# A second dense layer whose first tile is computed among the first layer's last outputs

**Trace summary.** One profiled execution on the slowest core, in us unless ns is written; L12 is line 12 of the kernel. 1 busy time (PEld: TensorE's weight loads), 2 busy tenths in 40 slices (PEclk: granted clock), 3 DMA queues, 4 the chain that ended last, 5 costly groups with the idle time before them and its releaser, 6 DMA issues. The chain is left out here.

```text
span 887.6 us, 13240 instructions
## 1 busy us (share of the span) xinstructions
PE 856.8 (97%) x4896; PEld 755.3 (85%) x4896; DVE 491.8 (55%) x1025; ACT 313.3 (35%) x564; POOL 259.9 (29%) x371
## 2 busy tenths in 40 slices
PE   3899999999999999999999999999988999999997
PEld 2799999999888888888888889999986888888886
DVE  6566666666547865433443343443846556556653
ACT  3455555555432223222322232232233322322322
POOL 6356666665559992000000000000600000000000
PEclk9999999999999999999999999999998999999999
DMA  7967575756403332000000000000210000000000
GB/s 171 163 132 162 122 160 124 166 119 142 115 12 98 108 104 60 1 1 1 0 1 1 1 1 1 1 0 1 96 47 1 24 24 24 24 24 24 22 14 36
DMA packets 87511, 51.63 MB, mean 58 GB/s; under 512 B 65184, under 2 KB 73376, under 8 KB 87456
## 3 DMA queue, kind: packets, MB, share of 16 engines
q1 hardware_dynamic: 86112, 50.59, 24.0%
q10 hardware_dynamic: 1344, 0.30, 0.2%
HBM read 27.28 MB, written 4.72 MB: 36 GB/s over the span
## 5 line engine op out<-in xcount | busy, mean ns | idle before, releaser
L1023 DVE TENSOR_TENSOR xT<-xT 128x512 f32<-128x512 f32 (+1 forms) x80 | 60.5, 757 | 134.3 <-ACT xT L984 134.3
L931 PE MATMUL ps_y<-g_hi,wout 128*128 128x512 f32 (+1 forms) x320 | 117.5, 367 | 0.2 <-DVE g_lo L1028 0.2
L916 PE MATMUL ps_h<-x_hi,win 128*128 128x512 f32 (+1 forms) x320 | 117.7, 368 | 0.0
L918 PE MATMUL ps_h<-x_hi,win 128*128 128x512 f32 (+1 forms) x320 | 117.5, 367 | 0.0
L933 PE MATMUL ps_y<-g_hi,wout 128*128 128x512 f32 (+1 forms) x320 | 117.5, 367 | 0.0
L932 PE MATMUL ps_y<-g_lo,wout 128*128 128x512 f32 (+1 forms) x320 | 117.5, 367 | 0.0
L917 PE MATMUL ps_h<-x_lo,win 128*128 128x512 f32 (+1 forms) x320 | 117.5, 367 | 0.0
L498 PE MATMUL ps_v<-v_raw,pT 128*128 128x65 f32 (+1 forms) x960 | 107.5, 254 | 1.2 <-DVE t_loc L739 1.2
L498 PEld LDWEIGHTS ps_v<-v_raw,pT 128*128 128x128 f32 (+1 forms) x960 | 101.2, 173 | 6.6 <-issue 4.5
L677 DVE CUSTOM_DVE_ANT_0 spent<-ps_s,mask 128x576 f32<-128x576 f32 (+4 forms) x160 | 81.6, 539 | 45.0 <-PE ps_s L439 44.5
L560 ACT ACTIVATE pT<-ps_x 128x512 f32<-128x512 f32 (+3 forms) x128 | 64.1, 501 | 99.9 <-PE ps_x L483 98.8
(11 more groups left out here) (132 smaller groups left out, 1684.6 us busy)
## 6 DMA issues: line engine op xcount, KB each, us to landing
stacked<-cut SPq DMA_DIRECT2D x64, 288.0 KB, 4.9
out<-res SPq DMA_DIRECT2D x18, 256.0 KB, 2.0
k_raw<-in_k SPq DMA_DIRECT2D x32, 128.0 KB, 2.5
v_raw<-in_v SPq DMA_DIRECT2D x32, 128.0 KB, 2.7
stage<-in_moe_w_in SPq DMA_DIRECT2D x16, 256.0 KB, 2.7
stage<-in_moe_w_out SPq DMA_DIRECT2D x16, 256.0 KB, 2.7
q_raw<-in_q SPq DMA_DIRECT2D x30, 128.0 KB, 3.8
stage<-in_moe_w_in SPq DMA_DIRECT2D x4, 512.0 KB, 3.3
```

What stands on the lines that cost most here:

```text
L916: pe.matmul(out, hi, x_hi[:, k, 0:n], start=(k == 0), stop=False)
L918: ins = pe.matmul(out, lo, x_hi[:, k, 0:n], start=False, stop=(k == KT - 1))
L931: pe.matmul(out, wout[:, f, HI, w], g_hi[:, r, 0:n], start=(f == 0), stop=False)
L1023: dve.tensor_tensor(r, r, r, ALU.mult).then_inc(square_done, 1)
```

**Old kernel.**

- time, median of 3 runs: 889.66 us (889.36 to 889.86)
- profiled execution, its own time: 889.27 us
- its span: 887.6 us
- PE busy: 856.8 us (97%), 4896 matmuls
- DVE, ACT, POOL busy: 491.8 us (55%), 313.3 us (35%), 259.9 us (29%)
- PE clock granted, 660 to 665, 665 to 670, 670 to 680, 680 to 760 us: 0.94, 0.71, 0.90, 0.99 of full speed
- an output copy of the first layer, 128x384, DVE L1034: 0.56 us
- last matmul of the first layer, start: 660.40 us

**Task.**

```python
def _moe_ref(x, w_in, w_out, s, b):          # x 2304x512, w_in 512x2048
    r = np.maximum(x @ w_in, 0.0)
    return (s * (r * r) + b) @ w_out         # w_out 2048x512

def _moe2_ref(x, w_in, w_out, g_ln):         # w_in 512x1024, w_out 1024x512
    h = x @ w_in
    e = np.exp(h - h.max(-1, keepdims=True))
    solu = h * e / (e.sum(-1, keepdims=True) + 1e-9)
    mu = solu.mean(-1, keepdims=True)
    var = ((solu - mu) ** 2).mean(-1, keepdims=True)
    return ((solu - mu) / np.sqrt(var + 1e-6) * g_ln) @ w_out
```

**Modification.** The second layer's programs run in the same block as the first layer's. On TensorE tile 0's hidden product comes after the last hidden product of the first layer, then the two output blocks that are left, then a wait for the copies of the outputs, then tile 1 and the rest. ACT and DVE cut tile 0's tokens within the last block of the first layer, and then do tile 1's cut, the output weights, tile 0's exponential and product, the last copies of the first layer, and the rest. The output weights of the second layer take the free half of `win`; the tokens and the late staged weights take the place of `x_hi` and `x_lo`, the tiles that of `g_hi`, `g_lo` and `wout`. Separately, for the last tile but one, `turned_high` waits for one result fewer.

```diff
         self.scale_and_shift = ctx.enter_context(nc.sbuf_tensor("sb_in", [P, 2], F32))
+        self.minus_half = ctx.enter_context(nc.sbuf_tensor("minus_half", [P, 1], F32))
...
+        def let_go():
+            sp.wait_ge(h_done, CHUNKS * FT)
+        return let_go
...
+        def last_outputs():
+            pe.wait_ge(relu_done, CHUNKS * FT)
             for f in range(FT - LAG, FT):
                 output(CHUNKS - 1, f)
-        return program, rest
+        def let_go():
+            pe.wait_ge(y_out_act, 2 * CHUNKS)
+            pe.wait_ge(y_out_dve, 2 * CHUNKS)
+        return program, rest, last_outputs, let_go
     act_engine = nc.scalar
...
-        def program(c, aside=None):
+        def program(c, aside=None, between=None):
             for f in range(FT):
                 if f == FT - 1 and c < CHUNKS - 1:
                     cut_chunk(act, c + 1)
                 relu_block(c, f)
+                if between and f == FT - 1:
+                    between()
                 round_block(c, f)
                 if aside:
                     aside(f)
...
-        def rest():
-            for c in range(1, CHUNKS):
+        def rest(between):
+            for c in range(1, CHUNKS - 1):
                 program(c)
+            program(CHUNKS - 1, None, between)
+        def last_copies():
             copy_out(CHUNKS - 1)
-        return begin, program, rest
+        return begin, program, rest, last_copies
     def vector(dve):
-        def square_block(c, f):
+        def square_block(c, f, between=None):
             n = c * FT + f + 1
             r = squares(c, f)
...
+            if between:
+                between()
             dve.wait_ge(g_hi_done, n)
             dve.tensor_tensor(g_lo[:, f % RING, 0:width(c)], r, g_hi[:, f % RING, 0:width(c)], ALU.subtract)\
...
+        def rest(between):
+            for c in range(CHUNKS - 1):
                 program(c)
+            program(CHUNKS - 1, between)
+        def last_copies():
             copy_out(CHUNKS - 1)
-        return begin, rest
+        return begin, rest, last_copies
...
+def solu_mlp(nc, whole, ctx, yT, ident, w_in, w_out, g_ln, out, stage, win):
...
-        return ctx.enter_context(nc.semaphore(name))
+        return whole.enter_context(nc.semaphore(name))
...
     STAGED = 4
-    vout_late = sb("vout_late", [P, FT - STAGED, DM])
     vin_hi, vin_lo = second_weights(win, KT, FF)
-    vout_hi, vout_lo = (sb(f"vout_{x}", [P, FT, DM], F32R) for x in ("hi", "lo"))
+    vout_hi, vout_lo = (win[:, FT + part * FT // 2:FT + (part + 1) * FT // 2, :, :]
+                        .rearrange("p f two n -> p (f two) n") for part in range(2))
     ln_gain, gain_landed, vout_landed = stage.ln_gain, stage.gain_landed, stage.vout_landed
     y_hi, y_lo = ([sb(f"y_{x}{s}", [P, KT, P], F32R) for s in range(2)] for x in ("hi", "lo"))
-    expo = [sb(f"expo{s}", [P, FF]) for s in range(2)]
+    vout_late = sb("vout_late", [P, FT - STAGED, DM])
     nT_hi, nT_lo = (sb(f"nT_{x}", [P, FT, P], F32R) for x in ("hi", "lo"))
     spare_hi, spare_lo = (sb(f"nT_spare_{x}", [P, FT, P], F32R) for x in ("hi", "lo"))
+    expo = [sb(f"expo{s}", [P, FF]) for s in range(2)]
...
-    minus_half = sb("minus_half", [P, 1])
+    minus_half = stage.minus_half
...
-    ident = sb("ident3", [P, P])
...
     def tile_of_y(t):
         return yT[:, :, bass.ds(t * P, P)]
...
+        def begin():
+            program(0, 0)
+        def rest():
+            for t in range(1, 4):
+                program(t, t % 2)
+            with pe.Fori(2, TILES // 2 - 1) as i:
+                for par in range(2):
+                    program(i * 2 + par, par)
+            last_three()
+        return begin, rest
...
+        def round_vout():
+            act.wait_ge(gain_landed, 16)
...
-                need(act, res_done, min(t, TILES - 2) if isinstance(t, int) else t)
+                need(act, res_done, t - 1 if isinstance(t, int) and t >= TILES - 2 else t)
...
-        for t in range(4):
-            program(t, t // 2, t % 2)
-        with act.Fori(2, TILES // 2 - 1) as i:
-            for par in range(2):
-                program(i * 2 + par, i, par)
-        last_three()
-    @block.vector
-    def _(dve):
+        def first_tile():
+            round_y(0, 0)
+        def begin():
+            round_y(1, 1)
+            round_vout()
+            exponentials(0, 0)
+        def rest():
+            round_y(2, 0)
+            for t in range(1, 4):
+                program(t, t // 2, t % 2)
+            with act.Fori(2, TILES // 2 - 1) as i:
+                for par in range(2):
+                    program(i * 2 + par, i, par)
+            last_three()
+        return first_tile, begin, rest
+    def vector(dve):
         def cut_y(t, par):
             dve.wait_ge(y_hi_done, t + 1)
             dve.tensor_tensor(y_lo[par][:, :, :], tile_of_y(t), y_hi[par][:, :, :],
                               ALU.subtract).then_inc(y_lo_done, 1)
-        cut_y(0, 0)
-        cut_y(1, 1)
-        dve.wait_ge(gain_landed, 16)
         def cut_vout(fs):
+            dve.wait_ge(gain_landed, 16)
             for f in fs:
                 dve.wait_ge(vout_hi_done, f + 1)
                 dve.scalar_tensor_tensor(out=vout_lo[:, f, :], in0=vout_raw(f),
                                          scalar=ln_gain[:, f:f + 1], in1=vout_hi[:, f, :],
                                          op0=ALU.mult, op1=ALU.subtract).then_inc(vout_cut, 1)
-        EARLY = FT // 2
-        cut_vout(range(EARLY))
+        EARLY = FT - 2
...
+        def first_tile():
+            cut_y(0, 0)
+        def begin():
+            cut_y(1, 1)
+            cut_vout(range(EARLY))
+            maximum(0, 0)
+            cut_vout(range(EARLY, FT))
+            multiply(0, 0)
+        def rest():
+            spread_of(0, 0)
+            normalise(0, 0)
+            cut_y(2, 0)
+            for t in range(1, 4):
+                program(t, t // 2, t % 2)
+            with dve.Fori(2, TILES // 2 - 1) as i:
+                for par in range(2):
+                    program(i * 2 + par, i, par)
+            last_three()
+        return first_tile, begin, rest
...
         win = whole.enter_context(nc.sbuf_tensor("win", [P, FF // P, 2, DM], F32R))
         with ExitStack() as ctx:
             layer = squared_relu_mlp(nc, whole, ctx, xT, moe_w_in, moe_w_out, moe_s, moe_b, stage, win)
+        with ExitStack() as ctx:
+            second = solu_mlp(nc, whole, ctx, xT, ident, moe2_w_in, moe2_w_out, moe2_g_ln, out, stage, win)
             block = ctx.enter_context(nc.Block())
             @block.sync
             def _(sp):
                 heads.sync(sp)
-                layer.sync(sp)
+                let_go = layer.sync(sp)
+                let_go()
+                second.sync(sp)
             @block.gpsimd
             def _(pool):
                 begin()
                 attend(range(HEADS, HEADS + 3))
                 rest()
+                second.gpsimd(pool)
             @block.tensor
             def _(pe):
-                attend, let_go = heads.tensor(pe)
-                program, rest = layer.tensor(pe)
-                def last_output(f):
+                attend, heads_gone = heads.tensor(pe)
+                program, rest, last_outputs, layer_gone = layer.tensor(pe)
+                first_tile, tiles = second.tensor(pe)
+                def last_turn(f):
                     if f == 1:
                         attend(range(HEADS + 1, HEADS + 3))
                     if f == 2:
-                        let_go()
+                        heads_gone()
                 attend(range(-6, HEADS + 1))
-                program(0, last_output)
+                program(0, last_turn)
                 rest()
+                first_tile()
+                last_outputs()
+                layer_gone()
+                tiles()
             @block.scalar
             def _(act):
-                attend, let_go = heads.scalar(act)
-                begin, program, rest = layer.scalar(act)
-                def last_output(f):
+                attend, heads_gone = heads.scalar(act)
+                cut, program, rest, last_copies = layer.scalar(act)
+                first_tile, begin, tiles = second.scalar(act)
+                def last_turn(f):
                     if f == 0:
                         attend(range(HEADS + 1, HEADS + 3))
                 attend(range(-2, HEADS - 1))
-                let_go()
-                attend(range(HEADS - 1, HEADS), begin)
+                heads_gone()
+                attend(range(HEADS - 1, HEADS), cut)
                 attend(range(HEADS, HEADS + 1))
-                program(0, last_output)
-                rest()
+                program(0, last_turn)
+                rest(first_tile)
+                begin()
+                last_copies()
+                tiles()
             @block.vector
             def _(dve):
                 attend = heads.vector(dve)
-                begin, rest = layer.vector(dve)
```

(58 more changed lines are left out.)

**After the run.** New time over old: 0.9888, so faster.

The changed kernel takes 879.62 us (median of 4 runs, 879.05 to 880.08) against 889.53 us beside it (889.36 to 889.86): ratio 0.9888, interval 0.9871 to 0.9905, 9.9 us less. Its profiled execution took 879.05 us with a span of 877.3 us (before 887.6).

A forecast was written before the change was run, and what follows sets the result against it. TensorE was taken to bound both dense layers. Join 2.35 + 3.79 + 1.8 + 1.7 - 1.5 = 8.1 us, with 1.4 at the end 9.5 us: 889.7 - 9.5 = 880.2 us, between 878.6 and 883.0.

The forecast's parts named there:

- The first pause: At the join, TensorE's 2.35 us wait behind the barrier and first token cuts would fall to about 0.5 us before tile 0.
- The second pause: TensorE's 3.79 us wait for the first normalised tile: its 4.06 us chain covered almost exactly by 18 matmuls lasting 4.1 us.
- The new pause for the first layer's copies: TensorE waits for VectorE's output copies, now behind tile 0's product: two of 0.56 us, about 1.0 us exposed.
- Low clock behind the first pause: Between the join's two waits, 42 matmuls take 11.42 us where 9.66 would do: 1.8 us to gain.
- Low clock behind the second pause: From 678.30 to 682.29, eight transposes and six matmuls take 3.99 us where 0.87 + 1.38 would do: 1.7 us.
- That short pauses would leave the clock alone: New join pauses of 0.5 and 1.0 us should not lower the clock, as after the 1.56 us pause near the end.
- The strongest way to a slower kernel: New pauses keep the clock low through roughly 16 us of TensorE join work, doubling it: about 896 us; slower given 0.02.
- The end: Last tile but one's high half no longer waits for the third last tile's result: 1.4 of the 1.56 us pause goes.

**Why the prediction was right.**

It said 880.2 us (878.6 to 883.0), faster; measured were 879.62 us. The cause of the 9.9 us: TensorE's two pauses between the layers, 2.35 us for the barrier and the first token cuts and 3.79 us for tile 0's softmax, shrank to 0.21 us, 0.70 us and none, and with them went the low clock that followed both. The join, the stretch from the first layer's last output blocks to tile 0's first output matmul, fell by 8.30 us in the profile, the rest behind it by 1.42 us. With one block but the old order of the work the kernel took 884.82 us: 5.2 us above the changed kernel. So the order (tile 0's product ahead of the two last output blocks, which then hide its softmax) is the larger part of the gain, and doing away with the boundary the smaller.

- The first pause: expected to fall from 2.35 to about 0.5 us; the profile shows 0.21 us of idle.
- The second pause: expected to be covered almost exactly. DVE ended tile 0's normalisation at 670.44 us and TensorE came to the turn (the transposing of those rows) at 670.99 us, so 0.55 us were to spare. With the wait for the first layer's copies moved as late as the turn, TensorE came earlier and waited 0.37 us: the balance was as close as said.
- The new pause for the first layer's copies: expected 1.0, measured 0.70 us. DVE got to its two copies at 665.59 us, as TensorE was ending the last output block, but took 1.11 us over them.
- Low clock behind the first pause: put at 1.8 us, 11.42 us for 42 matmuls against 9.66. The 11.42 us run to the modelled end of the last matmul; counted from start to start they are 11.26 us. With matmuls into unused places filling the pauses of the kernel before, the clock stayed full and the same 42 took 9.52 us, 1.7 us less.
- Low clock behind the second pause: put at 1.7 us, and here the size was nearly right and the cause only half so. The forecast counted 3.99 us from the turn to the first output matmul, with a start (682.29) taken from the chain of work that ended last; in the timeline that matmul starts at 682.12, which makes 3.82 us. With the clock kept full by filling matmuls it was still 3.25 us, since TensorE then waited 0.76 us for the turned rows, which DVE delivered late behind its last weight cuts. With those cuts moved forward as well it fell to 2.32 us, and the kernel before took 885.96 us; with the cuts moved alone it stayed at 3.79 us and the kernel took 889.34 us, no difference. So the full clock alone is worth 0.6 us there, the cuts alone nothing, and the two together 1.5 us. The forecast read a stretch with two limits side by side as having one. That the whole sum came out was luck in this place: the change happened to move the cuts too, which the forecast did not count; by these numbers some 0.9 us of the term hung on them.
- That short pauses would leave the clock alone: held. It stayed at 1.00 behind pauses of 0.21 and 0.70 us here and of 1.50 us in the one-block kernel with the old order, and fell behind 3.49 us there. The strongest way to a slower kernel, a low clock through the whole join, did not come about.
- The end: put at 1.4 us, measured 1.42 us in the profile; put back alone the wait costs 1.1 us (880.70), taken away alone from the kernel before it brings 1.2 us (888.16).

The Trainium skill, TensorE: Matmul & The Clock Gate, Part 1, has the array at one of two clocks, 1.2 or 2.4 GHz, the lower after idling, with the place of the transition varying from run to run. The trace agrees: the same 512-column matmuls come every 0.23 us or every 0.43 us. The low clock does vary between executions of the same work. In the profile of the kernel before, the clock from 680 to 685 us was 0.85. In that of the kernel before with only the wait at the end changed, which is the same up to there, it was 0.62:

```profile
680.00:685.00 5.00, 5.00 (x16) 3.93 (x15) 2.95 (x5) 1.77 (x4) 0.00 (x0) 0.62 0.00 0
```

That second low stretch lasted longer, and the join with it. The times go the same way: beside the experiments the kernel before took 888.42 to 890.10 us in the 21 executions with a mean clock of 0.983, and 886.57 to 887.33 us in the four with 0.986 or 0.987. With its pauses filled, its eleven executions lay between 887.40 and 888.31 us.

What stays open: 0.58 us of the difference of the spans lies ahead of the join, where nothing was changed. It is there already at the first product of the first dense layer, which starts at 264.98 us in the kernel before and at 264.36 us in the changed one. The kernel before with only the wait at the end changed, the same up to there, came to the join at 655.77 us, the kernel before itself at 656.41 us, so this is a variation between executions and no gain of the change. What sets it in the first 265 us was not traced.

**What to carry to other kernels.**

Where one stage hands over to the next, look for independent matmuls of the old stage that can be kept back, and put the new stage's first product ahead of them, so that its chain on the other engines runs behind them; merging the blocks without reordering gave less than half of the gain. Count a pause of the matmul engine with the low clock behind it, but before you credit the clock with all of a slow stretch, see when the operands of its end would have been ready at full clock. Take both ends of a stretch from the same view of the profile: here mixing two views made one stretch 0.17 us too long. Once the pauses are gone, small waits on copies can be moved to the first instruction that really needs what they free. Together with a new order on the other engine (its copies put where it waited anyway, the first token cut put earlier) this brought another 1.2 us here (878.42 against 879.62 us); moving the wait alone brought 0.4 us in the profile.

**What the runs showed of the hardware that was not expected.**

Adding 28 matmuls into unused places made the kernel before 1.5 us faster (887.90 against 889.39 us), because the clock then stayed full (1.00 from 660 to 685 us).

In the changed kernel's profile the clock is 0.63 from 20 to 40 us, in the profile of the kernel before 1.00, and TensorE's busy time there is the same (16.42 and 16.39 us of 20). The DMA engines were busy throughout (share 0.99 and 1.00), and the low clock cost nothing that shows: the execution with it came to the first dense layer 0.62 us earlier, not later.
